# Row sums and norms of an attention kernel: the constant as a second column of a reduction, the gates on GpSimd, the first loads and the first batch in another order

**Profiler page.** The page is one execution under the profiler, slowest core; times in us unless marked ns, Lnnn a source line. Parts: engine busy times, 40 slices in busy tenths (PEclk is TensorE's granted clock), DMA queues, the critical chain, the costliest instruction groups (busy, mean ns, idle before and its releaser), DMA issues.

```text
span 862.7 us, 13117 instructions
## 1 busy us (share of the span) xinstructions
PE 820.0 (95%) x4576; PEld 696.1 (81%) x4576; DVE 546.0 (63%) x1006; ACT 403.0 (47%) x897; POOL 334.0 (39%) x350
## 2 busy tenths in 40 slices
PE   3787799999999999999999999999999999999997
PEld 2565588888888888888888779999998888888886
DVE  5899875877966767777565342244435666666664
ACT  3787767756756645556545334425111222222222
POOL 3887557677655446546444313223110000000000
PEclk8988899999999999999999999999999999999999
DMA  5512337767575554464543547333300000000001
GB/s 145 179 34 61 109 101 246 231 212 252 173 263 181 158 178 150 130 205 151 177 128 113 162 144 302 122 123 125 119 1 13 25 12 24 24 24 24 24 13 37
DMA packets 67480, 105.63 MB, mean 122 GB/s; under 512 B 29024, under 2 KB 40288, under 8 KB 67168
## 3 DMA queue, kind: packets, MB, share of 16 engines
q1 hardware_dynamic: 67120, 104.85, 37.5%
q10 hardware_dynamic: 304, 0.05, 0.0%
HBM read 83.38 MB, written 21.50 MB: 122 GB/s over the span
## 4 chain that ended last, share of the span: by engine, by line
PE 87%; DVE 7%; POOL 2%; ACT 1%; issue 1%; DMA 1%; SPq 1%; ACTq 0%; POOLq 0%
PE banks L1443 23%; PE banks L1431 23%; PE banks L1501 11%; PE banks L1572 11%; PE banks L1407 5%; PE banks L1380 5%; PE banks L1335 3%; PE banks L1561 2%; DVE pt_lo L1065 1%; PE banks L1340 1%; PE banks L1352 1%; PE banks L1397 1%; DVE neg_max L1049 1%; DMA z_row<-in_z_prev 1%; POOL prob L696 1%
## 5 line engine op out<-in xcount | busy, mean ns | idle before, releaser
L1443 PE MATMUL banks<-g_hi,wr 128*128 128x512 f32 (+1 forms) x640 | 196.3, 375 | 1.2 <-POOL g_lo L718 0.8
L1443 PEld LDWEIGHTS banks<-g_hi,wr 128*128 128x128 f32 x640 | 118.5, 188 | 16.3 <-issue 1.8
L1431 PE MATMUL banks<-xc_hi,wr 128*128 128x512 f32 x384 | 130.4, 400 | 0.0
L696 POOL TENSOR_SCALAR prob<-prob,inv_sum,gate_all 128x576 f32<-128x576 f32 (+2 forms) x144 | 104.1, 733 | 56.6 <-DVE inv_sum L1058 56.5
L1443 PE MATMUL banks<-g_lo,wr 128*128 128x512 f32 (+1 forms) x320 | 117.6, 368 | 0.0
L714 POOL TENSOR_TENSOR g_lo<-gu,g_hi 128x512 fp32r<-128x512 f32 x48 | 62.4, 1301 | 123.4 <-ACT g_hi L833 123.4
L791 ACT ACTIVATE pt_hi<-banks 128x512 fp32r<-128x512 f32 x144 | 71.5, 518 | 57.4 <-PE banks L1380 55.6
L766 POOL TENSOR_TENSOR st<-st 128x1 f32<-128x1 f32 x18 | 9.9, 549 | 210.2 <-DVE st L1250 210.2
L1065 DVE TENSOR_TENSOR pt_lo<-banks,pt_hi 128x512 fp32r<-128x512 f32 x144 | 81.6, 586 | 7.9 <-ACT pt_hi L791 6.8
L784 ACT ACTIVATE prob<-banks,neg_max 128x576 f32<-128x576 f32 (+2 forms) x144 | 78.2, 550 | 14.9 <-DVE neg_max L1049 7.4
L1431 PEld LDWEIGHTS banks<-xc_hi,wr 128*128 128x128 f32 x384 | 72.7, 189 | 14.2
(11 more groups left out here) (127 smaller groups left out, 1804.1 us busy)
## 6 DMA issues: line engine op xcount, KB each, us to landing
wr<-split_w SPq DMA_DIRECT2D x96, 512.0 KB, 3.3
split_w<-wr SPq DMA_DIRECT2D x32, 512.0 KB, 4.5
k_raw<-in_k_t SPq DMA_DIRECT2D x16, 288.0 KB, 3.1
out<-o SPq DMA_DIRECT2D x18, 256.0 KB, 2.0
q_raw<-in_q_t SPq DMA_DIRECT2D x16, 256.0 KB, 2.8
vm_raw<-in_v_main SPq DMA_DIRECT2D x16, 256.0 KB, 3.0
wr_raw<-in_w_in SPq DMA_DIRECT2D x16, 256.0 KB, 4.0
wr_raw<-in_w_out SPq DMA_DIRECT2D x16, 256.0 KB, 3.6
```

Of the source, the lines that this page charges most:

```text
L696: pool.tensor_scalar(pr, pr, inv_sum[i % 2][:, columns(t, h)], gate, ALU.mult, ALU.mult).then_inc(prob_done, 1)
L1431: mm = pe.matmul(out_bank, w[:, a, k], x[:, k], start=(i == 0), stop=(i == 3 * KC - 1))
L1443: mm = pe.matmul(out_bank, w[:, a, k], g, start=(i == 0), stop=(i == 11))
```

**Starting point.**

- median of three runs: 867.05 us
- the profiled execution: 864.45 us
- its span (first to last instruction): 862.7 us
- outside the span: 1.75 us
- PE busy: 820.0 us (95%)
- DVE, ACT, POOL busy: 546.0, 403.0, 334.0 us
- first matmul of the feed-forward layers: at 111.77 us

**Computes.**

```python
scores = scale * np.matmul(q, k.transpose(0, 1, 3, 2))      # causal entries -1e9
scores = scores - scores.max(-1, keepdims=True)
a = np.exp(scores)
a /= a.sum(-1, keepdims=True) + 1e-09
local = np.matmul(a, v)
q_p = phi(q)                                                # x > 0: x + 1, else exp(x)
mem_norm = np.einsum('bhsd,bhd->bhs', q_p, z_prev)[..., None] + 1e-06
mem_out = np.einsum('bhsd,bhde->bhse', q_p, M_prev) / mem_norm
g = 1.0 / (1.0 + np.exp(-beta))[None, :, None, None]
attn = g * mem_out + (1 - g) * local
h = x @ w_in;  x = (h * sigmoid(h)) @ w_out                 # first layer
h = x @ w_in;  x = layer_norm(h * softmax(h)) * g_ln @ w_out  # second layer
```

**Modification.** The row sums `row_sum` and the norms get a second column that holds the constant (1e-9, 1e-6), set once by memsets on DVE; `sums` and `phi_two` add it by a reduction over the two columns where a scalar addition stood. The product of the norm's reciprocal with g goes from DVE (L1037) to POOL, at the head of `phi_last`. The gates are made on POOL but for the reciprocal, which stays on DVE. The corner of `qn_raw` is zeroed by DVE's first memset. The first phi is no longer ahead of step 0 but has steps of its own. `z_row` has its own semaphore and load function, `phi_e` doesn't wait for it, and the loads for the next pair's phi are issued after `phi_one` and `phi_times_z`, where both stood after `phi_two`. The weight loads start at step 185 instead of 145 and the four early splits stand later. All step tables have new numbers below `FIRST`, which goes from 1042 to 1012; from there on the tables are the same, 30 steps lower, but for some pieces of the fifth pair at the seam.

```diff
-FIRST = 1042
+FIRST = 1012
...
-SCORES_AT = steps([[0, 10, 119, 145], [183, 247, 312, 340], [387, 414, 445, 509], [574, 592, 640, 701], [757, 827,
...
+SCORES_AT = steps([[0, 9, 99, 128], [164, 193, 211, 255], [321, 347, 392, 420], [445, 509, 551, 580], [630, 735, 794,
...
-K_LOW_AT = steps([[], [157], [211], [473], [586], [759]], [-4])
-PHI_EXP_AT = steps([[], [230], [325], [504], [641], [829]], [-4])
+K_LOW_AT = steps([[], [156], [313], [320], [502], [665]], [-4])
+PHI_EXP_AT = steps([[71], [210], [337], [465], [653], [852]], [-4])
...
-W_HIGH_EARLY, W_LOW_EARLY = [307, 314, 524, 530], [339, 367, 543, 556]
+W_HIGH_EARLY, W_LOW_EARLY = [707, 750, 803, 810], [724, 764, 815, 828]
...
-            t, at = place(f"row_sum{i}", [P, NT], F32, at); row_sum.append(t)
+            t, at = place(f"row_sum{i}", [P, NT, 2], F32, at); row_sum.append(t)
...
-        norm, at = place("norm", [P, 4, TAIL + 1, 2], F32, at)
+        norm, at = place("norm", [P, 3, TAIL + 1, 2], F32, at)
+
+        norm_eps, at = place("norm_eps", [P, TAIL + 1, 2, 2], F32, at)
...
-                    sp.wait_ge(phi_z, n)
...
-                sp.dma_start(z_row[:], z_prev[i:i + 1].rearrange("o h d -> o (h d)").broadcast_to([P, 2 * D])).then_inc(qn_in, 16)
+
+            def load_z(n):
+                if n:
+                    sp.wait_ge(phi_z, n)
+                i = source(n)
+                sp.dma_start(z_row[:], z_prev[i:i + 1].rearrange("o h d -> o (h d)").broadcast_to([P, 2 * D])).then_inc(z_in, 16)
...
             load_qn(0)
+            load_z(0)
...
-                if s == 145:
+                if s == 185:
...
-                for i, _ in PHI_NORM_AT.get(s, ()):
+                for i, _ in PHI_SUM_AT.get(s, ()):
                     if i + 1 < NP:
                         load_qn(i + 1)
+                for i, _ in PHI_Z_AT.get(s, ()):
+                    if i + 1 < NP:
+                        load_z(i + 1)
...
+                pool.wait_ge(z_in, 16 * (i + 1))
...
-                pool.wait_ge(norm_step, 3 * (i + 1))
+                pool.wait_ge(norm_step, 2 * (i + 1))
+                if i:
+                    pool.wait_ge(phi_done, i)
+                pool.tensor_tensor(norm[:, 2], norm[:, 1], gate_all[:, 0, 0:2, source(i)].unsqueeze(1)
+                                   .to_broadcast([P, TAIL + 1, 2]), ALU.mult).then_inc(norm_gated, 1)
+                pool.wait_ge(norm_gated, i + 1)
                 by_head = phi[i % 2][:].rearrange("p t h d -> p (t h) d")
-                pool.tensor_tensor(by_head, by_head, norm[:, 3].rearrange("p t h -> p (t h)").unsqueeze(2)
+                pool.tensor_tensor(by_head, by_head, norm[:, 2].rearrange("p t h -> p (t h)").unsqueeze(2)
...
-            phi_times_z(0)
+            pool.wait_ge(gexp_done, 1)
+            pool.tensor_scalar(beta_row[:], beta_row[:], 1.0, None, ALU.add).then_inc(gate_done, 1)
+            pool.wait_ge(gate_done, 2)
+            pool.tensor_scalar(gate_all[:, 1, 0:2], gate_all[:, 0, 0:2], -1.0, 1.0, ALU.mult, ALU.add).then_inc(gate_done, 1)
+            pool.wait_ge(gate_done, 3)
+            for h in range(2):
+                r = slice(h * D, (h + 1) * D)
+                pool.tensor_copy(gate_all[r, 1, 2], gate_all[r, 1, h]).then_inc(gate_done, 1)
+                pool.wait_ge(gate_done, 4 + h)
...
-                               scale=1.0, accum_out=row_sum[i % 2][:, columns(t, h)]).then_inc(exp_done, 1)
+                               scale=1.0, accum_out=row_sum[i % 2][:, columns(t, h), 0]).then_inc(exp_done, 1)
...
-            act.wait_ge(pad_zeroed, 1)
-            act.activation(qn_raw[D:P, TAIL], prob[0][D:P, p_at(TAIL, 0) + TAIL, D:P].unsqueeze(1).to_broadcast([D, 2, D]), ACT.Copy)\
-                .then_inc(qn_zeroed, 1)
             q_high(0)
-            phi_e(0)
...
+            dve.memset(qn_raw[D:P, TAIL], 0.0).then_inc(qn_zeroed, 1)
...
+            for x in row_sum:
+                dve.memset(x[:, :, 1], 1e-9).then_inc(eps_set, 1)
+            dve.memset(norm_eps[:, :, :, 1], 1e-6).then_inc(eps_set, 1)
...
-                dve.tensor_reduce(norm[:, 0], phi_by_z[:], AX.X, ALU.add).then_inc(norm_sum, 1)
+                if i == 0:
+                    dve.wait_ge(eps_set, 3)
+                dve.tensor_reduce(norm_eps[:, :, :, 0], phi_by_z[:], AX.X, ALU.add).then_inc(norm_sum, 1)
                 dve.wait_ge(norm_sum, i + 1)
-                dve.tensor_scalar(norm[:, 1], norm[:, 0], 1e-6, None, ALU.add).then_inc(norm_step, 1)
-                dve.wait_ge(norm_step, 3 * i + 1)
-                dve.reciprocal(norm[:, 2], norm[:, 1]).then_inc(norm_step, 1)
-                dve.wait_ge(norm_step, 3 * i + 2)
+                dve.tensor_reduce(norm[:, 0], norm_eps[:], AX.X, ALU.add).then_inc(norm_step, 1)
+                dve.wait_ge(norm_step, 2 * i + 1)
                 if i:
-                    dve.wait_ge(phi_done, i)
-                dve.tensor_tensor(norm[:, 3], norm[:, 2], gate_all[:, 0, 0:2, source(p)].unsqueeze(1)
-                                  .to_broadcast([P, TAIL + 1, 2]), ALU.mult).then_inc(norm_step, 1)
+                    dve.wait_ge(norm_gated, i)
+                dve.reciprocal(norm[:, 1], norm[:, 0]).then_inc(norm_step, 1)
...
-                dve.tensor_scalar(inv_sum[i % 2][:, c], row_sum[i % 2][:, c], 1e-9, None, ALU.add).then_inc(eps_done, 1)
+                if i == 0 and n == 0:
+                    dve.wait_ge(eps_set, 3)
+                dve.tensor_reduce(inv_sum[i % 2][:, c], row_sum[i % 2][:, c], AX.X, ALU.add).then_inc(eps_done, 1)
...
-            phi_one(0)
-            dve.wait_ge(gexp_done, 1)
-            dve.tensor_scalar(beta_row[:], beta_row[:], 1.0, None, ALU.add).then_inc(gate_done, 1)
             dve.wait_ge(gate_done, 1)
             dve.reciprocal(gate_all[:, 0, 0:2], beta_row[:].rearrange("p (h i) -> p h i", h=2)).then_inc(gate_done, 1)
-            dve.wait_ge(gate_done, 2)
-            dve.tensor_scalar(gate_all[:, 1, 0:2], gate_all[:, 0, 0:2], -1.0, 1.0, ALU.mult, ALU.add).then_inc(gate_done, 1)
-            dve.wait_ge(gate_done, 3)
-            for h in range(2):
-                r = slice(h * D, (h + 1) * D)
-                dve.tensor_copy(gate_all[r, 1, 2], gate_all[r, 1, h]).then_inc(gate_done, 1)
-            dve.wait_ge(gate_done, 5)
...
+            pe.wait_ge(pad_zeroed, 2)
```

More of the change, by code:

```diff
@@ new lines @@
+HALVES_AT = steps([[316, 332, 372, 376], [503, 517, 557, 561], [685, 695, 734, 738], [867, 876, 907, 911], [1012,
+                     1015, 1016, 1016], [1021, 1024, 1025, 1025]], [11, 14, 15, 15])
+ADDS_AT = steps([[328, 345, 389, 393], [513, 523, 563, 568], [699, 704, 743, 747], [876, 881, 912, 917], [1012, 1015,
+                     1016, 1016], [1021, 1024, 1025, 1025]], [11, 14, 15, 15])
+Q_HIGH_AT = steps([[], [98], [253], [380], [529], [700]], [-9])
+Q_LOW_AT = steps([[], [110], [274], [389], [563], [708]], [-6])
@@ L117 @@
+PHI_NORM_AT = steps([[125], [263], [452], [540], [716], [1012]], [2])
+PHI_LAST_AT = steps([[138], [290], [465], [579], [737], [1013]], [3])
 SCORES_FIRST = (0, 5)
```

51 lines of the change are left out of this document (21 added, 30 removed), and 28 rows, old and new, of tables (EXPS_AT, HIGHS_AT, LOWS_AT, NORMS_AT).

**After the run.** Change in run time: -1.5%.

The changed kernel takes 853.51 us (median of four runs, 853.27 to 856.71) against 867.39 us of the kernel before in the same comparison (865.3 to 867.75): a ratio of 0.9853, 95% interval 0.9834 to 0.9871. That is 13.9 us less by the medians and 12.7 us (11.2 to 14.4) by the ratio; 9.3 were forecast. The profiled execution took 853.52 us, its span is 851.7 us.

What follows compares the result with a forecast made beforehand. PE alone was taken to bound the kernel from the first feed-forward matmul on, with no engine full before it. 6.86 - 1.15 + 4.3 - 0.7 = 9.3 us less gave a median of 857.7 us, range 853.0 to 862.5.

Steps and rivals of the forecast that it cites:

- The start: Front part: first row maximum at 8.94 instead of 15.80 us, a gain of 6.86 us, with 1.15 us against it.
- Rival 3: Phi's q, issued 2.9 us earlier, holds up the first k's load: 5.5 us slower, 872.5 us; chance 0.05.
- The sums: Front part: additions as reductions and the product with g off DVE save 8.6 us of DVE time, 3.6 by the bounds.
- I take half, 4.3 us: Front part: of the 8.6 us of DVE time saved, half shows in the kernel's time, 4.3 us.
- rival 1: Freed waits pass to DVE's next two-input operations, such as k's low part: gain only 4.0 us, 863.0 us; chance 0.14.
- The product on POOL: Front part: the product with g costs POOL about 0.55 us, five times 2.7 us; taken as nothing, bound 2.7.
- k's low parts: Front part: those of pairs 2 and 3, back to back ahead of pair 2's scores, cost 0.7 us, bound 2.7.
- I carry it as a fixed 750.9 us: From the first feed-forward matmul on, PE alone bounds the kernel and the change leaves that part at 750.9 us.
- Loads: Front part: weights asked for later, behind pair 3's q and k, cost nothing, as the DMA engines are a third busy.
- Rival 2: Nothing comes through: the front part ends on something else than its start and DVE, 867 us; chance 0.07.

Runs made afterwards that it cites:

- e4: The changed kernel, but with the loads for phi of pair 6 and later asked for behind phi's norm again, as before: 852.03 us, ratio to before 0.9837.
- e10: e4 with the old step tables, scalar additions and the product with g on DVE, so only the new start is left: 860.55 us, ratio 0.9931.
- e12: e4 with the scalar additions and the product with g on DVE both as before, new step tables kept: 861.93 us, ratio 0.9945.
- e2: The changed kernel with the old order of steps, scalar additions and the product with g on DVE: 861.50 us, ratio 0.9935.
- e1: The changed kernel with the order of the steps from before, new sums and product kept: 857.57 us, ratio 0.9902.
- e8: e4 with only the product with g back on DVE, the new sums kept: 858.83 us, ratio 0.9924.
- e7: e4 with the low part of pair 2's k on DVE at step 206 instead of 313: 853.16 us, ratio 0.9847.
- e3: The changed kernel with the two additions as scalar additions again, the product with g still on POOL: 860.44 us, ratio 0.9926.
- e9: The same program as e4 once more: 851.72 us, ratio to before 0.9856.
- e5: e4 with ten extra identity matmuls on PE ahead of the first scores: 851.51 us, ratio 0.9822.

**Why the prediction was right, and where not.**

**The whole: right, with luck in the size.** Two of its terms failed, in opposite directions. The front part got 14.65 us shorter where 9.3 were forecast, and the part behind, taken as fixed, gave 3.65 us back. Without that loss the program is e4, at 852.03 and 851.72 us in its two comparisons, and the forecast's range ended at 853.0; with it the median is 853.51.

**The start: right in its steps.** First maximum at 8.85 (8.94 forecast), second at 10.76 (10.55), first transposition at 14.87 (14.4). The start alone gains 6.0 us by the ratio (4.2 to 7.6) and 4.7 by the medians, where 6.86 - 1.15 = 5.7 was forecast; in e10's profile the feed-forward layers start 3.7 us earlier. Rival 3 has nothing for it: k is used at 4.34 us, earlier than the 4.94 of before. Its reading of the earlier trace rows was too broad: the DMA engines are at nine tenths or more from 2.4 to 3.4 us only, and fall off from there. One thing was missed: q's load comes late behind phi's, but it costs 0.17 us. Most of the other 0.3 us of the transposition is the split, which took 1.79 us and not 1.53.

**The sums: right in DVE's time, and "I take half, 4.3 us" failed.** 8.5 us came through on the new tables, and 2.9 on the old ones. By the groups, the additions and the product fell from 4.7 + 2.5 + 0.7 + 1.8 + 3.0 to 1.4 + 0.7 + 0.7 + 0.9 us, 9.0 less; 8.6 was forecast. DVE's busy time in the middle stretch fell only by 5.1. phi's first sum came in, and other instructions got longer. Their lines in e10 (new start alone), then in e12 (new tables too), for comparison with after's groups above:

```profile
L1048 DVE SCALAR_TENSOR_TENSOR phi<-qn_raw,phi 128x640 f32<-128x640 f32 x6 | 5.5, 909 | 2.6 <-ACT phi L840 2.5
...
L1112 DVE TENSOR_TENSOR xc_lo<-x_t,xc_hi 128x512 fp32r<-128x512 f32 x4 | 2.9, 736 | 0.0
...
L1039 DVE TENSOR_SCALAR k_hi<-k_raw 128x576 fp32r<-128x576 f32 x5 | 2.3, 452 | 0.0
```

```profile
L1112 DVE TENSOR_TENSOR xc_lo<-x_t,xc_hi 128x512 fp32r<-128x512 f32 x4 | 6.7, 1665 | 0.2
...
L1048 DVE SCALAR_TENSOR_TENSOR phi<-qn_raw,phi 128x640 f32<-128x640 f32 x6 | 5.0, 830 | 0.7 <-ACT phi L840 0.6
...
L1039 DVE TENSOR_SCALAR k_hi<-k_raw 128x576 fp32r<-128x576 f32 x5 | 3.5, 705 | 0.0
```

From e10 to e12, by the tables alone, xc_lo rose from 736 to 1665 ns and k_hi from 452 to 705. With the sums and the product on top they are at 1058 and 602 in after, and phi's sum went from 830 to 1029. So rival 1 has something for it (phi's sum here; on the old tables k_hi, 452 in e2 and 790 in e1), but the larger part of what seems passed on came with the order of the steps, and on the new tables DVE's saving went through nearly whole: 9.85 us of DVE, 8.5 us of time, where half was taken. Two things in the runs say why half was too little there. A blocked product stands ahead of pt_lo, on which PE waits (e8, 2.4 us at two places); and with both things PE is 12 to 14 us less at half clock, of which the worth is estimated only. On the old tables the same two things bring 2.9 us, so there half was too much. The step took its share from the busy times of the other engines, which show none of this: what stands behind a wait, the clock, or the order.

**The product on POOL: nothing, as taken**, and smaller than its price: 0.22 us (median of 16; in e1, on the old tables, 0.44), where the nearest rows, 128x1 at 0.55 us, were no good guide.

**k's low parts: not seen.** 0.7 us were counted (bound 2.7), e7 gave none back, and one of them takes 874 ns on average in the middle stretch of after, where it took 1182 before. The tables as a whole cost 1.2 us (not told from nothing) without the new sums and product, and are worth 4.2 beside them. The prediction had no term for the latter, and why they go together stays open.

**"I carry it as a fixed 750.9 us": failed.** It is 754.6. That sentence asked only what DVE and POOL save there, and the step "Loads" looked at the weights of the front part. But `load_qn` and `load_z` were moved for all 16 pairs, to a wait for a DVE instruction with weight loads behind it on SP. The 3.65 us of the profile make up for most of what the front gained beyond the forecast: 14.65 - 3.65 = 11.0 us of span, where 9.3 were forecast.

**The ledger, from the ratios.** Start -6.0 (-5.7 forecast); tables +1.2 (+0.7); sums and product on the new tables -8.5 (-4.3); early loads +0.6 in the new version, +2.6 in the kernel before (0). Each of these is uncertain by 2 us or so. The split also hangs on the order in which the parts are added: start -5.6 (e2, with the early loads), then sums and product -2.9 (e1), then the tables -4.2, gives the same 12.7. Rival 2 is out: with another start, and again with other sums, the end of the front part moved.

The version with the later loads (e4, e9) is at 852.03 and 851.72 us in its two comparisons, e5 at 851.51; their intervals overlap with that of the change, so none is a proven gain.

**What to carry to other kernels.**

Where two engines hinder each other, the cost of a wait isn't its length but what stands behind it: a 10-element product that is held up for 1.5 us in front of the instruction that PE needs makes PE wait about that much longer (1.6 us in e8). Taking away one of two such hindrances may bring little until the other is gone too (1.6 to 1.8 us each, 8.5 together), so try them together before giving one up. When a load is asked for earlier, write down for every pair or loop what its new wait holds up on the issuing queue, also in the part that "PE bounds". And look at the granted clock by stretch before sizing a term: after a wait the matmul engine can also be slower for a while.
